# Five score banks in batch 0, weight chunks spread over eight pairs, and other orders on GpSimd, ScalarE and SyncE, in a fused attention and two-layer network

## The chip, the cores and the metric

The kernel runs on one core of one Trainium2 chip. The metric is the device time of one execution in microseconds. TensorE does the matmuls, VectorE and ScalarE read the results out of PSUM, GpSimd works on data in SBUF alone, and SyncE issues nearly all DMAs. PSUM has 8 banks of 512 f32 columns.

## What is computed

```python
B, H, S, D = (4, 8, 576, 64)
scores = scale * np.matmul(q, k.transpose(0, 1, 3, 2))
scores = np.where(causal, -1000000000.0, scores)
scores = scores - scores.max(-1, keepdims=True)
a = np.exp(scores)
a /= a.sum(-1, keepdims=True) + 1e-09
local = np.matmul(a, v)
q_p = phi(q)                       # phi(x) = where(x > 0, x, exp(x) - 1) + 1
mem_ret = np.einsum('bhsd,bhde->bhse', q_p, M_prev)
mem_norm = np.einsum('bhsd,bhd->bhs', q_p, z_prev)[..., None] + 1e-06
mem_out = mem_ret / mem_norm
g = 1.0 / (1.0 + np.exp(-beta))[None, :, None, None]
x = g * mem_out + (1 - g) * local  # to (2304, 512)
h = x @ w_in                       # 512 -> 2048
x = np.where(h >= 1, h, np.where(h <= -1, 0.0, (h + 1) ** 2 / 4)) @ w_out
h = x @ w2_in
out = (np.maximum(h, 0.0) + alpha * np.minimum(h, 0.0)) @ w2_out
```

## The kernel before

The work goes by 16 pairs of heads (`PAIRS`), four pairs a batch (`HP`), four batches. A pair's causal scores are nine tiles (`TILES`): for either head rows 0 to 127, 128 to 255, 256 to 383 with 128, 256 and 384 keys (tiles 0 to 5), then rows 384 to 511 (tiles 6 and 7, 512 keys), and tile 8, the "tail", which holds the last 64 rows of both heads with 576 keys. Every f32 operand of a score is split in a rounded part and a residual (`k_hi`/`k_lo`; `q_hl` holds the rounded q in its upper half of partitions and the residual in the lower), so a score takes two matmuls and a third that adds the mask (lines 694 to 704). The tail's mask, line 697, comes once for each pair.

All engines run one loop over p from -1 to 15, written out by hand, with semaphores between them. In loop p the second part of pair p and the first part of pair p + 1 are worked on, and the inputs of pair p + 2 are made ready:

- TensorE (`attend_tensor`): `scores`; `turn_prob` turns blocks of probabilities; `turn_phi` and `turn_tails` turn phi(q); `memory` and `values` are the products with M and v, in bank 5. The turns use banks 3 and 4. From pair 4 on `fill` puts matmuls of the first layer (line 168, into banks 6 and 7) between these, 12 for each of its steps n; n takes chunk f of `wa_hi`/`wa_lo`, four chunks in each pair from 4 to 7.
- Score tiles lie in banks 0, 1 and 2 (`BANK`, `TAIL_AT`). `FREED[i]` says how many tiles, counted from the pair's first, have to be normalised before tile i may be written.
- VectorE (`attend_vector`): `lows` is the row maximum, `normalise` scales a tile after its exp, `rest_of_x` makes the residual of the attention's result, `make_phi` makes phi(q), `make_norm` the memory's norm from GpSimd's product.
- ScalarE (`attend_scalar`): `exps`, copies of turned blocks out of PSUM (`prT_out`, `phi_out`, `tails_out`), rounding of k and q (`round_k`, `round_q`), `exp_neg`, and `filled`, which copies a finished first-layer tile for the spill.
- GpSimd (`attend_gpsimd`): `times_z` (phi times z, line 375), `scale_k` (385), `times_norm` (380), `negatives` (368), `rest_of_k` (390), `rest_of_q` (401), and `split_w`, which makes a chunk's rounded part (407) and residual (409).
- SyncE (`attend_sync`) issues the loads one after the other and waits in front of each until its buffer is free. There is one buffer for raw k, raw q, natural q and z, and there are two for raw weight chunks (`w_in_stage`, filled at line 302).

`chunks(p)` says which chunks are loaded and split in loop p: two each in loops 2 and 3, four each in loops 4 to 6.

After the last pair the rest of the first layer, its second matmul and the second layer follow, with TensorE busy nearly all the time.

Of the kernel before, what the change touches and what calls it, by code (L numbers as in the profile page):

```python
# [13 lines left out]
P = 128  # L14
# [15 lines left out]
BANK = [2, 0, 1, 2, 0, 1, 0, 2, 0]  # L30
TAIL_AT = 224
HALF_S = S // 2

FREED = [-1, 0, 0, 1, 2, 3, 5, 4, 7]
# [42 lines left out]
PAIRS_IN_PLACE = PAIRS  # L77
# [20 lines left out]
def fused_kernel(nc, qT_in, kT_in, q_nat_in, v_in_, m_in_, z_in_, beta, w1_in, w1_out, w2_in, w2_out, alpha, out):  # L98
# [4 lines left out]
    with top:  # L103
# [69 lines left out]
        with ExitStack() as ctx:  # L173
# [72 lines left out]
            def score(i):  # L246
                if i == NT - 1:
                    return flat[:, TAIL_AT:TAIL_AT + S]
                return psum[:, BANK[i], 0:KEYS[i]]


            def in_place(p):
                return p < PAIRS_IN_PLACE

            def exp_tile(p, i):
                return score(i) if in_place(p) else prob_tile(i)
# [17 lines left out]
            def chunks(p):  # L274
                return {2: (0, 2), 3: (2, 4), 4: (4, 8), 5: (8, 12), 6: (12, 16)}.get(p, (0, 0))

            def attend_sync(sp):
                def load_k(p):
                    after(sp, s_klo, p + 1)
                    sp.dma_start(k_raw[:], kT_in[p]).then_inc(s_k, 16)  # L280

                def load_q(p):
                    after(sp, s_qlo, p + 1)
                    sp.dma_start(q_raw[:], qT_in[p]).then_inc(s_q, 16)
# [18 lines left out]

                for a in range(2):
# [4 lines left out]
                sp.dma_start(beta_in[:, 0:H], beta.partition_broadcast(P)).then_inc(s_beta, 16)  # L309
                load_vm(0)  # L310
                load_k(1)
                load_q(1)
                load_q_nat(1)
# [3 lines left out]
                load_q_nat(2)  # L317
                for p in range(PAIRS):
# [3 lines left out]
                    if live(p + 2):  # L322
                        load_z(p + 2)
# [14 lines left out]
                    if live(p + 3):  # L338
                        load_q(p + 3)
                        load_q_nat(p + 3)  # L340

            def attend_gpsimd(pool):
# [27 lines left out]
                def times_z(p):  # L370
                    pool.wait_ge(s_z, 16 * (p + 1))
                    pool.wait_ge(s_phi, p + 1)
                    if p > 0:
                        pool.wait_ge(s_qlo, p + 2)
# [12 lines left out]
                def rest_of_k(p):  # L387
                    pool.wait_ge(s_ks, p)
                    after(pool, s_score, NT * (p - 1))
                    pool.tensor_tensor(k_lo[p % 2][:], k_raw[:], k_hi[p % 2][:].bitcast(F32), ALU.subtract)\  # L390
                        .then_inc(s_klo, 1)
# [23 lines left out]
                for p in range(-1, PAIRS):  # L415
                    first, last = chunks(p)
                    if live(p + 1):
                        times_z(p + 1)
                    if live(p + 2):
                        scale_k(p + 2)  # L420
                    for f in range(first, (first + last) // 2):
                        split_w(f)
                    if live(p + 1):
                        times_norm(p + 1)
                    if live(p + 2):
                        negatives(p + 2)
                        rest_of_k(p + 2)
                    for f in range((first + last) // 2, last):
                        split_w(f)
                    if live(p + 2):  # L430
                        if last:
                            pool.wait_ge(s_wlo, last)
                        rest_of_q(p + 2)

            def attend_scalar(act):
# [14 lines left out]
                def exps(p, i):  # L450
                    act.wait_ge(s_low, NT * p + i + 1)
                    if not in_place(p):
                        if i == 0 and p > 0:
                            act.wait_ge(s_turn, USE[2, p - 1] + 1)
                        if i == 6 and p > 0:
                            act.wait_ge(s_turn, USE["tail", p] + 1)
                    act.activation(exp_tile(p, i), score(i), ACT.Exp, bias=low[:, i:i + 1],  # L457
# [45 lines left out]

                for a in range(2):
# [4 lines left out]
                act.wait_ge(s_beta, 16)  # L509
                act.activation(beta_exp[:, 0:H], beta_in[:, 0:H], ACT.Exp, scale=-1.0).then_inc(s_gate, 1)  # L510
                exp_neg(0)
                act.wait_ge(s_zero, 1)
                for p in range(-1, PAIRS):
                    here, ahead, two_ahead = live(p), live(p + 1), live(p + 2)
                    if here:
# [4 lines left out]
                        exps(p, 8)  # L520
                        prT_out(p, 2)
# [3 lines left out]
                    if two_ahead:  # L525
# [712 lines left out]
```

## Time and profile before

| what | us |
|---|---|
| median of 3 runs | 1096.89 (1096.17 to 1097.07) |
| profiled execution | 1095.84 |
| its span | 1094.0 |
| TensorE busy | 1022.6 (93%) |
| VectorE busy | 562.2 (51%) |
| ScalarE busy | 443.1 (41%) |
| GpSimd busy | 254.6 (23%) |
| mean granted TensorE clock | 0.978 |

Busy shares are over the whole span, which holds stages with different limits. The pair loops take the first 400 us or so; only those are touched by the change. The rows below are from the profile's page and from closer looks at the trace of that one execution; times are microseconds from the span's start. An idle time in square brackets stands ahead of an instruction, with what ended it.

### The profile page before, as it was taken

To read this page: it belongs to the slowest core of one execution; us is meant where nothing else is said; L and a number is where in the kernel's file an instruction comes from. 1 tells how busy PE (TensorE), PEld (TensorE's weight loads), DVE (VectorE), ACT (ScalarE), POOL (GpSimd) and SP (SyncE) were. 2 spreads that over 40 slices of the span, in tenths; PEclk is the share of its full clock that TensorE was granted. 3 is DMA by queue.
4 is the path that set the end of the run, shared out by engine and by line. 5 is a ranking of instruction groups with operands and counts; after the bars stand their busy time and mean duration, and the time that the engine had idled before them with its cause. 6 is when DMAs were issued, how large, how long until landed. Compare 5 with 4: busy or idle time off the path is not lost.

```text
span 1094.0 us, 14468 instructions
## 1 busy us (share of the span) xinstructions
PE 1022.6 (93%) x5328; PEld 825.8 (75%) x5328; DVE 562.2 (51%) x1197; ACT 443.1 (41%) x915; POOL 254.6 (23%) x189
## 2 busy tenths in 40 slices
PE   3776888899999999989999998999999999999998
PEld 2554665677777778888888886888888888888897
DVE  6776544566666650016478767533443343443443
ACT  4574444466656644435456655321211211121111
POOL 6365564544434402400012211021000000000000
PEclk9888888899999999999999999999999999999999
DMA  5323344433444114634255533010100000010010
GB/s 179 105 85 105 114 140 152 132 114 114 154 139 141 66 49 139 199 107 126 59 164 154 165 103 108 25 54 20 39 1 1 18 22 1 1 39 1 1 39 20
DMA packets 49125, 92.70 MB, mean 85 GB/s; under 512 B 5536, under 2 KB 13728, under 8 KB 49056
## 3 DMA queue, kind: packets, MB, share of 16 engines
q1 hardware_dynamic: 49056, 91.78, 26.4%
q8 instruction: 43, 0.70, 0.3%
q14 instruction: 26, 0.21, 0.1%
HBM read 68.17 MB, written 23.59 MB: 84 GB/s over the span
## 4 chain that ended last, share of the span: by engine, by line
PE 76%; POOL 6%; DMA 6%; DVE 5%; ACT 3%; issue 2%; SPq 1%; ACTq 0%; POOLq 0%
PE psum L1040 18%; PE psum L1021 18%; PE psum L168 15%; PE psum L1018 14%; DMA h_in<-spill 3%; DMA w_in_stage<-in_w_in 3%; PE psum L711 2%; PE psum L701 2%; PE psum L760 2%; PE psum L753 2%; PE psum L694 1%; POOL q_hl L401 1%; POOL wa_lo L409 1%; DVE low L612 1%; POOL k_lo L390 1%
## 5 line engine op out<-in xcount | busy, mean ns | idle before, releaser
L929 ACT ACTIVATE g_hi<-h_in 128x512 fp32r<-128x512 f32 (+1 forms) x160 | 93.7, 586 | 341.4 <-PE psum L1021 266.8
L934 DVE TENSOR_TENSOR g_lo<-h_in,g_hi 128x512 fp32r<-128x512 f32 (+1 forms) x160 | 103.8, 649 | 153.3 <-ACT g_hi L929 153.0
L457 ACT ACTIVATE psum<-psum,low 128x128 f32<-128x128 f32 (+1 forms) x144 | 76.0, 528 | 136.1 <-DVE low L612 135.3
L168 PE MATMUL psum<-x_hi,wa_hi 128*128 128x512 f32 (+1 forms) x320 | 124.8, 390 | 4.5 <-ACT stage L140 4.5
L168 PE MATMUL psum<-x_lo,wa_hi 128*128 128x512 f32 (+1 forms) x320 | 127.5, 398 | 0.0
L1018 PE MATMUL psum<-g_hi,wb_hi 128*128 128x512 f32 (+1 forms) x320 | 118.8, 371 | 6.0 <-DVE g_lo L934 5.6
L168 PE MATMUL psum<-x_hi,wa_lo 128*128 128x512 f32 (+1 forms) x320 | 121.9, 381 | 0.0
L1018 PE MATMUL psum<-g_lo,wb_hi 128*128 128x512 f32 (+1 forms) x320 | 117.8, 368 | 0.0
L1018 PE MATMUL psum<-g_hi,wb_lo 128*128 128x512 f32 (+1 forms) x320 | 117.8, 368 | 0.0
L1040 PE MATMUL psum<-x_hi,wa_lo 128*128 128x512 f32 (+1 forms) x320 | 117.7, 368 | 0.0
L1040 PE MATMUL psum<-x_lo,wa_hi 128*128 128x512 f32 (+1 forms) x320 | 117.7, 368 | 0.0
L1040 PE MATMUL psum<-x_hi,wa_hi 128*128 128x512 f32 (+1 forms) x320 | 117.6, 368 | 0.0
L1021 PE MATMUL psum<-wb_hi,g_hi 128*128 128x512 f32 x288 | 112.2, 390 | 0.0
L1021 PE MATMUL psum<-wb_hi,g_lo 128*128 128x512 f32 x288 | 112.2, 390 | 0.0
L1021 PE MATMUL psum<-wb_lo,g_hi 128*128 128x512 f32 x288 | 112.0, 389 | 0.0
L1148 DVE TENSOR_SCALAR part<-psum,alpha_in 128x512 f32<-128x512 f32 (+1 forms) x80 | 55.7, 697 | 105.1 <-PE psum L1040 105.1
L612 DVE TENSOR_REDUCE low<-psum 128x1 f32<-128x128 f32 (+1 forms) x144 | 74.5, 518 | 66.8 <-PE psum L703 62.1
L629 DVE TENSOR_SCALAR prob<-psum,total_inv,rest 128x128 f32<-128x128 f32 (+1 forms) x144 | 92.2, 640 | 5.2
L911 DVE TENSOR_SCALAR part<-h_in 128x512 f32<-128x512 f32 (+1 forms) x80 | 48.1, 602 | 80.3 <-DMA h_in<-spill 80.1
L701 PE MATMUL psum<-k_hi,q_hl 128*128 128x128 f32 (+3 forms) x128 | 52.4, 410 | 36.6 <-DVE prob L629 29.8
L866 POOL TENSOR_TENSOR wb_lo<-w_stage,wb_hi 128x512 fp32r<-128x512 f32 x32 | 41.2, 1290 | 158.5 <-ACT wb_hi L862 158.5
L1018 PEld LDWEIGHTS psum<-g_hi,wb_hi 128*128 128x128 f32 x320 | 60.3, 188 | 19.8 <-issue 10.1
(99 smaller groups left out, 1887.6 us busy)
## 6 DMA issues: line engine op xcount, KB each, us to landing
spill<-stage SPq DMA_DIRECT2D x64, 256.0 KB, 3.3
h_in<-spill SPq DMA_DIRECT2D x64, 256.0 KB, 2.7
q_raw<-in_qT SPq DMA_DIRECT2D x15, 640.0 KB, 4.1
k_raw<-in_kT SPq DMA_DIRECT2D x15, 576.0 KB, 4.2
w_stage<-in_w_out SPq DMA_DIRECT2D x32, 256.0 KB, 2.9
q_nat<-in_q_nat SPq DMA_DIRECT2D x16, 320.0 KB, 4.0
v_nat<-in_v_nat SPq DMA_DIRECT2D x16, 320.0 KB, 4.5
w_in_stage<-in_w_in SPq DMA_DIRECT2D x16, 256.0 KB, 5.0
```

The costliest lines, as they stand in the source:

```text
L168: mm = pe.matmul(hid1(n), w[:, f, c * P:c * P + P], x[:, c, at:at + t], start=step == 0, stop=step == STEPS - 1)
L457: act.activation(exp_tile(p, i), score(i), ACT.Exp, bias=low[:, i:i + 1], accum_out=total[:, i:i + 1]).then_inc(s_exp, 1)
L612: dve.tensor_reduce(low[:, i:i + 1], score(i), AX.X, ALU.max, negate=True).then_inc(s_low, 1)
L629: dve.tensor_scalar(prob_tile(i), exp_tile(p, i), total_inv[:, i:i + 1], column, ALU.mult, ALU.mult).then_inc(s_scaled, 1)
L701: pe.matmul(score(i), q_hl[par][:, a, t * P:t * P + P], k[:, a, 0:KEYS[i]], start=n == 0, stop=False)
L911: dve.tensor_scalar(part[:, n % 2, 0:t], h_in[:, n % H_RING, 0:t], -1.0, 1.0, ALU.max, ALU.min)\
L929: act.activation(g_hi[:, n % G_RING, 0:t], h_in[:, n % H_RING, 0:t], ACT.Copy).then_inc(s_ghi, 1)
L934: dve.tensor_tensor(g_lo[:, n % G_RING, 0:t], h_in[:, n % H_RING, 0:t], g_hi[:, n % G_RING, 0:t].bitcast(F32), ALU.subtract).then_inc(s_gl ...
L1018: mm = pe.matmul(psum[:, 4 * (k % 2) + m, 0:t], w[:, f, cols], g, start=f == 0 and i == 0, stop=f == FT - 1 and i == 2)
L1021: mm = pe.matmul(psum[:, m, :], g[:, cols], w[:, f, :], start=f == 0 and i == 0, stop=f == FT - 1 and i == 2)
L1040: mm = pe.matmul(hid2(n), w[:, f, c * P:c * P + P], x[:, c, 0:t], start=c == 0 and i == 0, stop=c == KC - 1 and i == 2)
L1148: dve.tensor_scalar(part[:, n % 2, 0:t], hid2(n), 0.0, alpha_in[:, f:f + 1], ALU.min, ALU.mult)\
```

## The change

- Pairs 0 to 3 use five banks for the first eight score tiles, `BANK5` = 2, 0, 1, 6, 7, 2, 0, 1, and the tail lies in banks 6 and 7, with `FREED5`. The later pairs keep the old three banks.
- Two chunks of weights are loaded and split in each of loops -1 to 6.
- GpSimd: `split_w` of the first chunk stands right behind `times_z`, ahead of `scale_k`; `rest_of_k` ahead of `negatives`; the residuals of k and q are each made in two instructions, one for each head, with a wait between the two of q.
- ScalarE: `round_k` comes before the third block's copy, `exp_neg` after the second x is rounded.
- VectorE: `make_phi` moves from the end of the loop before to behind `normalise(p, 6)`, `make_norm` behind `rest_of_x(p, 0)`.
- SyncE: natural q is loaded one loop later, ahead of z; beta comes first of all, v and M of pair 0 after the k of pair 1.
- TensorE: only the sixth tile of pair 0 moves, ahead of `turn_phi(0)`. A pair's first score waits for one head's residuals, and its fourth for the other's.

```diff
+BANK5 = [2, 0, 1, 6, 7, 2, 0, 1]
+BANK3 = [2, 0, 1, 2, 0, 1, 0, 2]
+TAIL5_AT = 6 * 512 + 224
+FREED5 = [-3, -2, -1, 0, 0, 1, 2, 3, 5]
+FREED3 = [-1, 0, 0, 1, 2, 3, 5, 4, 7]
...
             def chunks(p):
-                return {2: (0, 2), 3: (2, 4), 4: (4, 8), 5: (8, 12), 6: (12, 16)}.get(p, (0, 0))
+                return (2 * p + 2, 2 * p + 4) if -1 <= p < FT // 2 - 1 else (0, 0)
...
                 def rest_of_q(p):
                     pool.wait_ge(s_qhi, p + 2)
-                    pool.wait_ge(s_klo, p + 2)
-                    pool.tensor_tensor(q_hl[p % 2][D:P], q_raw[D:P], q_hl[p % 2][D:P].bitcast(F32), ALU.subtract)\
-                        .then_inc(s_qlo, 1)
+                    pool.wait_ge(s_neg, p + 1)
+                    for a in range(2):
+                        if a:
+                            pool.wait_ge(s_qlo, 2 * p + 1)
+                        pool.tensor_tensor(q_hl[p % 2][D:P, a], q_raw[D:P, a], q_hl[p % 2][D:P, a].bitcast(F32),
+                                           ALU.subtract).then_inc(s_qlo, 1)
...
                         times_z(p + 1)
+                    if first < last:
+                        split_w(first)
                     if live(p + 2):
                         scale_k(p + 2)
-                    for f in range(first, (first + last) // 2):
-                        split_w(f)
                     if live(p + 1):
                         times_norm(p + 1)
                     if live(p + 2):
+                        rest_of_k(p + 2)
                         negatives(p + 2)
-                        rest_of_k(p + 2)
-                    for f in range((first + last) // 2, last):
-                        split_w(f)
+                    if first < last:
+                        split_w(first + 1)
+                        pool.wait_ge(s_wlo, last)
                     if live(p + 2):
-                        if last:
-                            pool.wait_ge(s_wlo, last)
                         rest_of_q(p + 2)
...
                         prT_out(p, 1)
                         exps(p, 8)
+                    if two_ahead:
+                        round_k(p + 2)
+                    if here:
                         prT_out(p, 2)
...
                     if here:
                         lows(p, 7)
                         normalise(p, 6)
                         if ahead:
-                            make_norm(p + 1)
+                            make_phi(p + 1)
                         lows(p, 8)
...
-                    freed = NT * p + FREED[i]
-                    after(pe, s_scaled if in_place((freed - 1) // NT) else s_exp, freed)
+                    after(pe, s_scaled, NT * p + (FREED5 if p < HP else FREED3)[i])
```

GpSimd's row in one loop with chunks. Before, in loop 3 (`phi,z_row` is `times_z`, `wa_hi` and `wa_lo` are `split_w`):

```order
L375 TENSOR_TENSOR expneg<-phi,z_row 128x640 [waits s_qlo,s_phi,s_z]
L385 TENSOR_SCALAR k_raw<-k_raw 128x1152 [waits s_khi]
L407 CAST wa_hi<-w_in_stage 128x512 [waits s_wstage0]
L409 TENSOR_TENSOR wa_lo<-w_in_stage,wa_hi 128x512 [waits s_whi]
L380 TENSOR_TENSOR phi<-phi,norm_gate 128x640 [waits s_norm]
L368 TENSOR_SCALAR expneg<-q_nat 128x640 [waits s_norm,s_qn]
L390 TENSOR_TENSOR k_lo1<-k_raw,k_hi1 128x1152 [waits s_score,s_ks]
L407 CAST wa_hi<-w_in_stage 128x512 [waits s_wstage1]
L409 TENSOR_TENSOR wa_lo<-w_in_stage,wa_hi 128x512 [waits s_whi]
L401 TENSOR_TENSOR q_hl1<-q_raw,q_hl1 64x1280 [waits s_klo,s_qhi,s_wlo]
```

And now, in loop 1, as in every loop up to 6:

```order
L378 TENSOR_TENSOR expneg<-phi,z_row 128x640 [waits s_qlo,s_phi,s_z]
L414 CAST wa_hi<-w_in_stage 128x512 [waits s_wstage0]
L416 TENSOR_TENSOR wa_lo<-w_in_stage,wa_hi 128x512 [waits s_whi]
L388 TENSOR_SCALAR k_raw<-k_raw 128x1152 [waits s_khi]
L383 TENSOR_TENSOR phi<-phi,norm_gate 128x640 [waits s_norm]
L394 TENSOR_TENSOR k_lo1<-k_raw,k_hi1 128x576 [waits s_score,s_ks]
L394 TENSOR_TENSOR k_lo1<-k_raw,k_hi1 128x576
L371 TENSOR_SCALAR expneg<-q_nat 128x640 [waits s_norm,s_qn]
L414 CAST wa_hi<-w_in_stage 128x512 [waits s_wstage1]
L416 TENSOR_TENSOR wa_lo<-w_in_stage,wa_hi 128x512 [waits s_whi]
L408 TENSOR_TENSOR q_hl1<-q_raw,q_hl1 64x640 [waits s_neg,s_qhi,s_wlo]
L408 TENSOR_TENSOR q_hl1<-q_raw,q_hl1 64x640 [waits s_qlo]
```

The first chunk has moved ahead of the scaling of k, and the wait for `s_khi` with it behind.

SyncE's queue around the chunks of a loop, before (loop 3):

```order
L297 DMA m_diag<-in_m_diag 128x128 [waits s_av]
L298 DMA v_nat<-in_v_nat 128x640
L292 DMA z_row<-in_z 128x128 [waits s_phiz]
L302 DMA w_in_stage<-in_w_in 128x512 [waits s_wlo]
L280 DMA k_raw<-in_kT 128x1152 [waits s_klo]
L302 DMA w_in_stage<-in_w_in 128x512 [waits s_wlo]
L284 DMA q_raw<-in_qT 128x1280 [waits s_qlo]
L288 DMA q_nat<-in_q_nat 128x640 [waits s_phi]
```

And now (loop 1):

```order
L299 DMA m_diag<-in_m_diag 128x128 [waits s_av]
L300 DMA v_nat<-in_v_nat 128x640
L290 DMA q_nat<-in_q_nat 128x640 [waits s_phi]
L294 DMA z_row<-in_z 128x128 [waits s_phiz]
L304 DMA w_in_stage<-in_w_in 128x512 [waits s_wlo]
L282 DMA k_raw<-in_kT 128x1152 [waits s_klo]
L304 DMA w_in_stage<-in_w_in 128x512 [waits s_wlo]
L286 DMA q_raw<-in_qT 128x1280 [waits s_qlo]
```

Natural q has moved to the front; the chunk stands behind z, whose row waits for the z product (`s_phiz`), in both.

VectorE between tile 6 and the tail, before (`norm<-expneg` is the first instruction of `make_norm`, and waits for `s_phiz`):

```order
L629 TENSOR_SCALAR prob<-psum,total_inv,rest 128x512 [waits s_turn,s_inv]
L598 TENSOR_REDUCE norm<-expneg 128x10 [waits s_phiz]
L601 TENSOR_SCALAR norm_eps<-norm 128x10 [waits s_norm]
L603 RECIPROCAL norm_inv<-norm_eps 128x10 [waits s_norm]
L605 TENSOR_TENSOR norm_gate<-norm_inv,gate 128x10 [waits s_norm]
L612 TENSOR_REDUCE low<-psum 128x1 [waits s_score]
```

And now:

```order
L629 TENSOR_SCALAR prob<-psum,total_inv,rest 128x512 [waits s_turn,s_inv]
L589 SCALAR_TENSOR_TENSOR phi<-q_nat,expneg 128x640 [waits s_turn,s_expneg]
L613 TENSOR_REDUCE low<-psum 128x1 [waits s_score]
L621 TENSOR_SCALAR total_eps<-total 128x1 [waits s_exp]
L623 RECIPROCAL total_inv<-total_eps 128x1 [waits s_inv]
```

The wait for GpSimd's product no longer stands ahead of the tail's maximum; phi, which waits for ScalarE's `s_expneg`, does.

## Rows read from the trace of the kernel before

**Rows 1.** The profile's page: span, and share of each engine in the chain

```profile
span 1094.0 us, 14468 instructions
...
PE 76%; POOL 6%; DMA 6%; DVE 5%; ACT 3%; issue 2%; SPq 1%; ACTq 0%; POOLq 0%
```

**Rows 2.** Stretches: length; busy us (count) by engine; clock, DMA share, GB/s

```profile
29.95:50.36 20.41, 15.87 (x101) 11.23 (x100) 14.88 (x43) 12.69 (x32) 10.15 (x6) 0.87 0.33 101
...
90.59:115.26 24.67, 18.11 (x110) 12.74 (x110) 15.12 (x43) 12.90 (x32) 13.97 (x11) 0.87 0.31 104
...
207.26:238.14 30.88, 26.13 (x149) 19.15 (x148) 16.44 (x47) 14.96 (x36) 14.13 (x8) 0.89 0.48 153
238.14:261.76 23.62, 23.62 (x150) 18.14 (x149) 15.32 (x44) 14.97 (x36) 10.24 (x6) 1.00 0.42 127
```

**Rows 3.** Waits of TensorE, 0 to 400 us: total, times, longest

```profile
PE psum L701 <- DVE prob L629: 29.8, 14, 5.0
```

**Rows 4.** Timeline, VectorE, loop 3: start, duration, instruction, idle before

```profile
93.53 0.82 DVE L598 TENSOR_REDUCE norm<-expneg 128x10 f32<-128x640 f32 x1 [4.45 <-POOL expneg L375]
```

**Rows 5.** Timeline, GpSimd, loop 3 and the start of loop 4

```profile
91.97 1.53 POOL L375 TENSOR_TENSOR expneg<-phi,z_row 128x640 f32<-128x640 f32 x1 [0.17 <-POOL q_hl L401]
99.69 1.15 POOL L385 TENSOR_SCALAR k_raw<-k_raw 128x1152 f32<-128x1152 f32 x1 [6.19 <-ACT k_hi L448]
100.78 0.61 POOL L407 CAST wa_hi<-w_in_stage 128x512 fp32r<-128x512 f32 x1
...
102.72 1.25 POOL L380 TENSOR_TENSOR phi<-phi,norm_gate 128x640 f32<-128x640 f32 x1
...
104.74 2.63 POOL L390 TENSOR_TENSOR k_lo<-k_raw,k_hi 128x1152 fp32r<-128x1152 f32 x1
111.39 0.61 POOL L407 CAST wa_hi<-w_in_stage 128x512 fp32r<-128x512 f32 x1 [4.02 <-DMA w_in_stage<-in_w_in]
...
113.45 2.93 POOL L401 TENSOR_TENSOR q_hl<-q_raw,q_hl 64x1280 fp32r<-64x1280 f32 x1
116.55 1.55 POOL L375 TENSOR_TENSOR expneg<-phi,z_row 128x640 f32<-128x640 f32 x1 [0.17 <-POOL q_hl L401]
```

**Rows 6.** Timeline, SyncE's queue, loop 3; landing of the chunk of 94.09

```profile
91.82 0.33 SPq L284 DMA_DIRECT2D q_raw<-in_qT  x1
...
94.09 0.43 SPq L302 DMA_DIRECT2D w_in_stage<-in_w_in  x1
...
DMA to landing us min/median/max: 4.9/4.9/4.9
```

**Rows 7.** Timeline, GpSimd and VectorE, around 21 us

```profile
21.23 2.90 POOL L401 TENSOR_TENSOR q_hl<-q_raw,q_hl 64x1280 fp32r<-64x1280 f32 x1
21.45 3.36 DVE L588 SCALAR_TENSOR_TENSOR phi<-q_nat,expneg 128x640 f32<-128x640 f32 x1
```

**Rows 8.** Timeline, GpSimd, first product of loop 0

```profile
24.94 1.53 POOL L375 TENSOR_TENSOR expneg<-phi,z_row 128x640 f32<-128x640 f32 x1 [0.81 <-DVE phi L588]
```

**Rows 9.** Loop 5: queue, landing of the chunk of 149.63, GpSimd's later rows

```profile
146.86 0.33 SPq L284 DMA_DIRECT2D q_raw<-in_qT  x1
...
149.63 0.95 SPq L302 DMA_DIRECT2D w_in_stage<-in_w_in  x2
...
DMA to landing us min/median/max: 6.8/6.8/6.8
...
171.73 0.61 POOL L407 CAST wa_hi<-w_in_stage 128x512 fp32r<-128x512 f32 x1 [6.69 <-DMA w_in_stage<-in_w_in]
...
178.81 1.53 POOL L375 TENSOR_TENSOR expneg<-phi,z_row 128x640 f32<-128x640 f32 x1 [0.17 <-POOL q_hl L401]
```

**Rows 10.** Timeline, TensorE, turn of phi in loop 9

```profile
274.23 0.60 PE L721 MATMUL psum<-ident,phi 128*128 128x128 f32 x4
```

**Rows 11.** Stretches, as rows 2: the same work behind a stand and without

```profile
214.76:238.14 23.38, 23.37 (x134) 17.28 (x135) 13.36 (x39) 13.74 (x34) 10.24 (x6) 0.90 0.47 152
264.05:285.39 21.34, 21.34 (x136) 16.29 (x135) 13.36 (x39) 13.70 (x34) 10.24 (x6) 1.00 0.45 143
```

More of the change, by code:

```diff
@@ L244, in fused_kernel, with tail_at, bank, score @@
             s_turn_sb = sem("s_turn_sb")
-            def score(i):
-                if i == NT - 1:
[L248 to L256, printed above, removed]
+            def tail_at(p):
+                return TAIL5_AT if p < HP else TAIL3_AT
+            def bank(p, i):
+                return (BANK5 if p < HP else BANK3)[i]
+            def score(p, i):
+                if i == NT - 1:
+                    return flat[:, tail_at(p):tail_at(p) + S]
+                return psum[:, bank(p, i), 0:KEYS[i]]
             def prob_tile(i):
@@ L308, in attend_sync @@
                 load_z(0)
-                sp.dma_start(beta_in[:, 0:H], beta.partition_broadcast(P)).then_inc(s_beta, 16)
+                load_k(1)
                 load_vm(0)
-                load_k(1)
                 load_q(1)
+                for f in range(*chunks(-1)):
+                    load_w(f)
                 load_q_nat(1)
@@ L451, in exps @@
                     act.wait_ge(s_low, NT * p + i + 1)
[L452 to L457, printed above, removed]
+                    act.activation(score(p, i), score(p, i), ACT.Exp, bias=low[:, i:i + 1],
                                    accum_out=total[:, i:i + 1]).then_inc(s_exp, 1)
@@ L555, in attend_scalar @@
                         round_x(p, 1)
+                    if two_ahead:
+                        exp_neg(p + 2)
                     if ahead:
@@ L636, in rest_of_x @@
                                       x_hi[:, p % HP, at:at + n].bitcast(F32), ALU.subtract).then_inc(s_xlo, 1)
+                make_gate()
                 rest_of_first_q(0)
                 rest_of_first_q(1)
-                make_gate()
-                make_phi(0)
                 for p in range(-1, PAIRS):
-                    here, ahead, two_ahead = live(p), live(p + 1), live(p + 2)
+                    here, ahead = live(p), live(p + 1)
                     if here:
@@ L656, in attend_vector @@
                     if ahead:
+                        if here:
+                            make_norm(p + 1)
                         lows(p + 1, 1)
+                        if not here:
+                            make_phi(p + 1)
                         for i in range(2, 6):
@@ L665, in attend_vector @@
                         rest_of_x(p, 1)
-                    if two_ahead:
-                        make_phi(p + 2)
                     if ahead:
@@ L700, in scores @@
                         for n, k in enumerate((k_hi[par], k_lo[par])):
-                            pe.matmul(score(i), q_hl[par][:, a, t * P:t * P + P], k[:, a, 0:KEYS[i]],
+                            pe.matmul(score(p, i), q_hl[par][:, a, t * P:t * P + P], k[:, a, 0:KEYS[i]],
                                       start=n == 0, stop=False)
-                        pe.matmul(psum[:, BANK[i], t * P:t * P + P], ident16[:], hide16[:],
+                        pe.matmul(psum[:, bank(p, i), t * P:t * P + P], ident16[:], hide16[:],
                                   start=False, stop=True).then_inc(s_score, 1)
@@ L762, in values @@
                     mm.then_inc(s_av, 1)
-                for i in range(5):
+                for i in range(6):
                     scores(0, i)
@@ L767, in attend_tensor @@
                 turn_tails(-1)
-                scores(0, 5)
                 scores(0, 6)
```

55 lines of the change are left out of this document (24 added, 31 removed).

## The prediction, made before the changed kernel had run

> **What bounds the kernel now.** I read the page first, for what ends last over the whole span: TensorE is on 76% of the chain, and GpSimd and DMA, which move no matmul, still have 12% of it [rows 1]. So some stretch is not TensorE's. The table of stretches shows which. I cut it at the causal mask of each pair's tail scores (line 697), one per pair, at 29.95 us for pair 0, then 50.36, 69.82, 90.59, 115.26, 145.42, 175.99, 207.26, 238.14 and 261.76 us. "Loop p" is pass p of the pair loop. From 238.14 on TensorE is busy all of a 23.62 us stretch at a granted clock of 1.00, and each later pair takes the same: nothing but TensorE's own work sets the time there. The stretches before it that hold the same work take 30 to 31 us; 90.59 to 115.26, with no feed matmuls in it, takes 24.67, and the pair that starts at 29.95, also without feed, 20.41 [rows 2]. The four long ones from 115.26 to 238.14 lose 122.9 - 4 x 23.62 = 28.4 us against the steady pair. That is the most that loops 4 to 7 can give.
>
> What TensorE waits for is a score bank: 29.8 us on scores whose bank VectorE has yet to free [rows 3]. VectorE in turn stands 4.45 us at `make_norm` for GpSimd's phi times z [rows 4], and GpSimd comes to that product late because its loop is long: in loop 3 the product starts at 91.97 and again, after the q residual of 113.45, at 116.55. Inside that loop GpSimd stands for the weight chunk's load, 4.02 us before the cast at 111.39 [rows 5]. So with chunks in the loop the circle runs z product, norm, tail scores, exp, rounding of k, k residual, load of the chunk, q residual, z product.
>
> **The orders.** The change cuts that circle at `make_norm`: VectorE no longer stands for GpSimd between tile 6 and the tail, and k is rounded before the third block of transposes. The five banks take the bank waits of batch 0 away; by FREED5 a score waits for a tile that lies at least four back, where it was two for the tail and the first blocks. Taken alone these edits leave VectorE's own work, about 15 us of a loop [rows 2], below what follows. The cost of banks, of the moved `make_phi` and `make_norm` and of the earlier rounding is therefore nothing so long as GpSimd is later; what would show if that cover went is rival B.
>
> **The new circle on GpSimd.** Chunks now stand in loops -1 to 6, two each. In a loop GpSimd does the z product, then at once the first chunk; but SP issues that chunk's load behind the z row of two pairs on, which waits for this same z product. In the old order the scaling of k stood between, and its wait (until 99.69) hid the load. The second chunk's load stands behind the k load, which waits for the k residual, as before. So both loads are now exposed in every loop. I count one loop from Q, the issue of q_raw at the end of the q residual (91.82 in loop 3) [rows 5, 6]:
> - the chunk's load is issued at 94.09 and lands 4.9 us later, at 98.99: Q + 7.17. The same loads stand ahead of it in the new order, so I take it as it is;
> - first chunk, 1.94 (100.78 to 102.72): 9.11. Scaling of k, 1.09: 10.20. Norm product, 1.25 and a gap of 0.09: 11.54;
> - k residual, 2.63 and 0.15 for being two instructions: 14.3. The negatives (0.7) now lie in the wait for the second chunk, 4.02 from the end of the k residual to 111.39: 18.3;
> - second chunk, 2.06: 20.4. q residual, 2.93 and 0.15 for its two halves: 23.5.
> To this comes `make_phi`. Its one long case is 3.36 us against 0.82 elsewhere, and it lay beside a q residual of 2.90 us: it ended 0.7 us after that one [rows 7]. From the turn of phi to `make_phi` VectorE now has some 8.5 to 9 us of work (the rest of three tiles, both of the last lows, the second x), and GpSimd from the end of its norm product to the start of the q residual has 9: the two meet. Each shift costs GpSimd 0 to 0.8 us; I take 0.5. A loop is 24.0 us.
> The Trainium skill ("SBUF — State Buffer", section "SBUF: two separate sides") says that VectorE with two SBUF inputs and GpSimd hold one port pair exclusively for a whole instruction; this trace's 3.36 us agrees. By it the halved q residual lets `make_phi` in after 1.5 us at most, and GpSimd pays the whole 0.8: 24.3 us for a loop.
>
> **Start.** In loop -1 the old z product of pair 1 starts at 24.94 [rows 8]. Now k of pair 1 is rounded before the first exp, which waits for its load, and two chunks are added. From the old start, moved 0.5 us by beta's load in front: first chunk landed at about 15.5, split to 17.5, scaling 18.6, norm product 19.9, k residual 22.7, negatives 23.5, chunk 25.4, q residual 28.5, `make_phi` 0.5: about 29.1, 4.2 later. Between the ends: 27.5 if the loads land 1.5 earlier, 30.
>
> **Loops 0 to 3**, four of 24.0: the z product of pair 5 starts at 125.2 where it was at 116.55. So batch 0 loses here, in spite of its banks, some 8.6 us at that mark. (It gained in loops 2 and 3 by TensorE's side, and lost more in loops 0 and 1, which had no chunk and took 19 to 21 us.)
>
> **Loops 4 to 6.** GpSimd's circle has one thing more: spills in front of the chunks on the same queue. In loop 5 a chunk issued 2.77 us after Q landed 6.8 us later, Q + 9.6, and the second pair was waited for 6.69 us [rows 9]. There is one chunk less in each burst now: 256 KB, 0.6 us at the rate at which the bursts land. Loop 4 has the spill in the second burst alone: 24.6. Loop 5: 1.8 more on the first load: 26.4. So the z product of pair 7 starts at 125.2 + 24.6 + 26.4 = 176.2, where it was at 178.81. TensorE's turn of phi of pair 7 waits for the norm product: 176.2 + 8.85 + 1.94 + 1.09 + 1.34 = 189.4. From that turn to the tail mark TensorE has 11.16 us of work at full clock (274.23 to 285.39, the next mark) [rows 10, 11]. TensorE has then stood about 3 us. After the 4.75 us stand before 214.76 the work from there to 238.14 took 23.38 us at a granted clock of 0.90, and the same work 21.34 at 1.00 [rows 11]; of these 2.04 I take 1.5. Tail mark of pair 7: 202.1, was 207.26.
>
> **Loop 7** has no chunks, so TensorE sets it: 23.62. Tail mark of pair 8 at 225.7 in place of 238.14: 12.4 us gained. After it I see no change: TensorE fills each pair, the third block of transposes leaves ScalarE 1.15 us later yet about 0.2 us before TensorE asks for it; if that is missed, it costs up to 0.3 us in eight loops. The profiled execution is 1095.84 us (span 1094.0 and 1.84 around it), 1.05 below the median. 1095.84 - 12.4 = 1083.4, and in terms of the median 1084.5; I say 1084.
>
> **Rivals.** A is the sum above. Its unknowns: the landing of the exposed loads (each 0.6 either way, seven loops deep, though not all in one direction), the start (1.5), the meeting of `make_phi` (0 to 0.8 for six loops). That makes 1077 to 1092.
> B: GpSimd is not the bound, as the loads are hidden or land sooner, by 2.5 us or more in a loop. Then loops 0 to 3 take 21 us or less, and the tail mark of pair 4 stays at about 115; loops 4 to 7 take 23.62 each: pair 8 at 209.5, 28.6 us gained, 1068. For it speaks that all of the change's moves shorten the circle on VectorE and ScalarE. Against it speaks the queue's order, which is plain in the code.
> C, the slower side: the two exposed loads land in every loop as late as the latest ones seen, first at Q + 9.6 and second after 6.69 [rows 9]. A loop of batch 0 is then 24.0 + 2.4 + 2.7 = 29.1 us, four of them cost 20 us more than in A, loops 4 and 5 another 7: about 1111. It decides at 12.4 / 6 = 2.1 us more a loop, over the six that lie between the start and pair 7. Against it: without a spill no load took so long.
> D, that nothing measurable changes: loads about 2 us a loop later than in A, 1095 to 1099.
>
> **Numbers.** A 0.62, B 0.22, C 0.10, D 0.06. The measurement tells about 0.2% (2.2 us) from no change: faster 0.84, same 0.06, slower 0.10. The range takes A and half the way to B and to C: 1071 to 1095.
>
> **What would show it.** In the new profile: GpSimd idle twice in each of loops 0 to 6 with the chunk's load as releaser, about 5.5 us before the first cast and 3.3 before the second; z products 24 us apart in batch 0, the one of pair 5 near 125; TensorE waiting for GpSimd's phi (the turn of phi), and hardly for a score bank; tail marks near 202 and 226 for pairs 7 and 8, then 23.62 apart. I am wrong in the ring if the casts wait under 3 us or the products are 21 apart; wrong in the end if marks after pair 8 are over 23.8 apart; and wrong in the mechanism if TensorE's waits in loops 0 to 3 still name VectorE's tiles.

## The result, and the profile after

| what | before | after |
|---|---|---|
| median | 1096.13 us (1093.43 to 1097.07, 8 runs) | 1093.02 us (1089.58 to 1094.07, 8 runs) |
| ratio after/before | | 0.9966, 95% interval 0.9950 to 0.9982 |
| profiled execution | 1095.84 us | 1089.58 us |
| its span | 1094.0 us | 1087.8 us |
| tail mark of pair 8 | 238.14 us | 234.71 us |
| tail mark of pair 15, the last | 403.52 us | 400.07 us |

The change makes the kernel 0.34% faster, 3 us and not 12. The prediction had the sign and, as the rows below show, the mechanism; it had the gain three to four times too large.

The stretches between tail marks, as in [rows 2] (length; busy us and count of TensorE, its weight loads, VectorE, ScalarE, GpSimd; granted clock; DMA share; GB/s):

```profile
28.29:52.15 23.86, 14.40 (x101) 11.35 (x100) 14.49 (x42) 12.28 (x30) 13.74 (x12) 0.86 0.33 109
52.15:76.29 24.14, 15.98 (x101) 12.26 (x100) 15.41 (x44) 13.13 (x32) 14.08 (x13) 0.79 0.33 107
76.29:100.84 24.55, 15.46 (x101) 11.58 (x99) 16.00 (x44) 13.12 (x32) 14.71 (x13) 0.86 0.32 105
100.84:127.58 26.74, 17.88 (x111) 13.06 (x110) 18.36 (x47) 14.39 (x35) 16.95 (x15) 0.87 0.29 97
127.58:153.21 25.63, 23.85 (x150) 18.07 (x149) 16.24 (x44) 15.08 (x36) 13.43 (x12) 1.00 0.42 131
153.21:183.25 30.04, 26.03 (x150) 19.85 (x149) 15.73 (x44) 15.07 (x36) 16.94 (x14) 0.89 0.39 121
183.25:211.08 27.83, 25.43 (x149) 19.39 (x148) 15.78 (x43) 15.07 (x36) 14.24 (x13) 0.94 0.42 130
211.08:234.71 23.63, 23.63 (x149) 18.15 (x148) 15.51 (x44) 14.97 (x36) 12.59 (x10) 1.00 0.57 176
```

Batch 0 has become slower: the stretch that took 20.41 us takes 23.86, and the four up to the mark of pair 4 take 99.3 us together, where they took 85.3. The mark of pair 4 stands at 127.58, 12.3 us later than before, in spite of five score banks. The four behind it take 107.1 us, where they took 122.9. The difference of the two is the gain, with 1.7 us from an earlier first mark: -13.98 + 15.75 + 1.66 = 3.43 us. From pair 7's mark on each pair takes 23.62 or 23.63 us; in the kernel before that pace began one pair later, at pair 8's mark [rows 2]. The two long stretches, 30.04 and 27.83 us, hold more than waits: TensorE is busy for 26.03 and 25.43 us in them, at a granted clock of 0.89 and 0.94, and for 23.63 us at 1.00 in the stretch behind.

Who waits for whom, 0 to 245 us (total, times, longest), against [rows 3]; the first line is of the kernel before:

```profile
POOL wa_hi L407 <- DMA w_in_stage<-in_w_in: 27.6, 7, 6.7
```

```profile
POOL wa_hi L414 <- DMA w_in_stage<-in_w_in: 77.9, 15, 7.7
...
PE psum L722 <- POOL phi L383: 32.3, 8, 6.5
...
PE psum L702 <- DVE prob L629: 8.9, 3, 3.9
```

GpSimd's waits for chunk loads have gone from 27.6 us to 77.9. TensorE's waits for score tiles on this line have gone from 29.8 us to 8.9; it now waits 32.3 us for GpSimd's normalised phi, at the place that the prediction named. Most of the wait was moved from VectorE's tiles to GpSimd's product. Of the 8.9 us, 5.0 lie in loop 3 (two waits, at 105.70 and 113.43), whose new tiles are those of pair 4 and so lie in three banks again.

GpSimd's timeline of loop 0, against [rows 5]:

```profile
31.25 1.54 POOL L378 TENSOR_TENSOR expneg<-phi,z_row 128x640 f32<-128x640 f32 x1 [0.17 <-POOL q_hl L408]
38.82 0.61 POOL L414 CAST wa_hi<-w_in_stage 128x512 fp32r<-128x512 f32 x1 [6.03 <-DMA w_in_stage<-in_w_in]
...
40.86 1.15 POOL L388 TENSOR_SCALAR k_raw<-k_raw 128x1152 f32<-128x1152 f32 x1
41.97 1.26 POOL L383 TENSOR_TENSOR phi<-phi,norm_gate 128x640 f32<-128x640 f32 x1
43.19 2.77 POOL L394 TENSOR_TENSOR k_lo<-k_raw,k_hi 128x576 fp32r<-128x576 f32 x2
46.04 0.72 POOL L371 TENSOR_SCALAR expneg<-q_nat 128x640 f32<-128x640 f32 x1
50.27 0.61 POOL L414 CAST wa_hi<-w_in_stage 128x512 fp32r<-128x512 f32 x1 [3.51 <-DMA w_in_stage<-in_w_in]
...
52.33 3.62 POOL L408 TENSOR_TENSOR q_hl<-q_raw,q_hl 64x640 fp32r<-64x640 f32 x2
56.12 1.54 POOL L378 TENSOR_TENSOR expneg<-phi,z_row 128x640 f32<-128x640 f32 x1 [0.17 <-POOL q_hl L408]
```

One product to the next takes 24.87 us, of which 9.5 are the two waits for loads. Nothing else idles GpSimd but 0.17 us at the product. The wait for the rounded k, 6.19 us in loop 3 of the old order, where it hid the first load [rows 5], is gone from this loop, and the load is exposed in its place. SyncE's queue in the same loop, against [rows 6]:

```profile
31.11 0.33 SPq L286 DMA_DIRECT2D q_raw<-in_qT  x1
...
32.91 0.43 SPq L294 DMA_DIRECT2D z_row<-in_z  x1
33.38 0.43 SPq L304 DMA_DIRECT2D w_in_stage<-in_w_in  x1
45.98 0.33 SPq L282 DMA_DIRECT2D k_raw<-in_kT  x1
46.35 0.43 SPq L304 DMA_DIRECT2D w_in_stage<-in_w_in  x1
```

The first chunk's load follows the z row, the second the k load. The first is issued 2.27 us behind q, as in [rows 6], and lands after 5.4 us where that one took 4.9.

The mark of the last pair comes 3.45 us earlier, and the profiled span is 6.2 us shorter. The other 2.8 us fall behind the pair loops, for the most part in these stretches:

```profile
496.60:596.60 100.00, 98.33 (x521) 84.55 (x520) 69.07 (x134) 54.94 (x98) 10.89 (x9) 1.00 0.40 124
596.60:696.60 100.00, 97.38 (x424) 78.75 (x424) 67.20 (x97) 52.95 (x81) 17.55 (x14) 1.00 0.35 108
```

The stretches of before that answer to them, 500 to 600 and 600 to 700 us, have TensorE busy 97.36 and 96.66 us, 1.7 less in all. The change touches no instruction there. The runs of the changed kernel lie from 1089.6 to 1090.0 (three) and from 1092.8 to 1094.1 (five), so the profiled one is among its shortest, and I count this part as variation from run to run; no experiment was made on it.

### The profile page after: what moved, and what is told of

It reads as the page before. It is cut to its first block, busy times and chain, and to the rows that moved or that the text cites. A ratio compares the mean times of both kernels' runs of the same rounds, so it can differ in the third digit from the quotient of the medians.

```text
span 1087.8 us, 14513 instructions
## 1 busy us (share of the span) xinstructions
PE 1014.7 (93%) x5328; PEld 826.2 (76%) x5328; DVE 562.8 (52%) x1197; ACT 443.9 (41%) x915; POOL 263.3 (24%) x219
## 4 chain that ended last, share of the span: by engine, by line
PE 75%; DMA 10%; POOL 8%; issue 2%; SPq 2%; DVE 2%; ACT 1%; ACTq 0%; POOLq 0%
PE psum L1040 18%; PE psum L1021 18%; PE psum L171 15%; PE psum L1018 13%; DMA w_in_stage<-in_w_in 7%; DMA h_in<-spill 3%; POOL q_hl L408 2%; PE psum L712 2%; PE psum L702 2%; POOL k_lo L394 2%; POOL wa_lo L416 2%; PE psum L761 1%; PE psum L754 1%; PE psum L695 1%; PE psum L744 1%
## 5 line engine op out<-in xcount | busy, mean ns | idle before, releaser
L917 ACT ACTIVATE part<-part,half_col 128x512 f32<-128x512 f32 (+1 forms) x80 | 54.1, 676 | 47.1 <-DVE part L911 46.2
```

Of the source, the lines that this page charges most:

```text
L917: act.activation(u, u, ACT.Square, bias=half_col[:, 0:1], scale=0.5).then_inc(s_square, 1)
```

## The experiments

Theory R is the prediction's own: GpSimd's loop, with two exposed loads in it, sets loops 0 to 6. Its rival V says that VectorE's and TensorE's chain of tiles sets them, and the waits for loads only fill time that is free anyway. All medians below are of comparisons with the kernel before on the same chip; the ratio is the one to trust across groups.

### Take the exposed loads out

```diff
                 load_k(2)
+                load_w(2)
+                load_w(3)
                 load_q(2)
                 for p in range(PAIRS):
-                    first, last = chunks(p)
+                    first, last = chunks(p + 1)
...
-                    for f in range(first, (first + last) // 2):
-                        load_w(f)
...
                         load_k(p + 3)
+                    if first < last:
+                        load_w(first)
                     if p >= 4:
                         spill_h(sp, 4 * (p - 4) + 1)
-                    for f in range((first + last) // 2, last):
-                        load_w(f)
+                    if first < last:
+                        load_w(first + 1)
```

> The changed kernel, but SyncE issues both chunks of the next loop a loop earlier: behind the k load and ahead of the q load, so that no chunk's load waits for the z product of its own loop. Theory R (GpSimd's circle with two exposed chunk loads, 5.6 to 7.7 and 3.3 to 5.4 us, sets loops 0 to 6): both waits vanish, a loop of GpSimd shrinks from 24.6 to about 15.5 us, batch 0 then goes at 17 to 20 us a loop by VectorE and TensorE, loops 4 to 7 at TensorE's 23.62; the tail mark of pair 8 falls from 234.7 to 195 to 203, and the time from 1093 to 1054 to 1062. Rival V (VectorE's and TensorE's tiles set the loops, the waits on loads are filler): under 5 us gained, 1088 or more.

Measured: 1061.27 us (1060.06 to 1063.0), ratio 0.9674 (0.9652 to 0.9697). No instruction of a compute engine was touched, and the buffers are the same two; only the place of 14 of the 16 chunk loads in SyncE's queue differs. In its trace the casts follow the products at once, and the product now waits for phi on VectorE (two loops of GpSimd, rows of the product and of the casts):

```profile
49.80 1.53 POOL L380 TENSOR_TENSOR expneg<-phi,z_row 128x640 f32<-128x640 f32 x1 [1.61 <-DVE phi L591]
51.27 0.61 POOL L416 CAST wa_hi<-w_in_stage 128x512 fp32r<-128x512 f32 x1
...
62.40 0.61 POOL L416 CAST wa_hi<-w_in_stage 128x512 fp32r<-128x512 f32 x1
...
64.45 3.21 POOL L410 TENSOR_TENSOR q_hl<-q_raw,q_hl 64x640 fp32r<-64x640 f32 x2
69.28 1.53 POOL L380 TENSOR_TENSOR expneg<-phi,z_row 128x640 f32<-128x640 f32 x1 [1.62 <-DVE phi L591]
```

and the stretches between its tail marks:

```profile
47.84:67.32 19.48, 13.89 (x102) 10.75 (x100) 14.85 (x44) 12.90 (x32) 14.18 (x13) 0.91 0.41 132
67.32:87.63 20.31, 13.88 (x101) 10.62 (x100) 14.86 (x44) 12.90 (x32) 14.47 (x13) 0.92 0.41 129
...
110.27:133.89 23.62, 23.62 (x150) 18.15 (x149) 15.32 (x43) 14.96 (x36) 14.24 (x13) 1.00 0.51 173
```

Batch 0 goes at 19.5 to 20.3 us a pair and at 22.6 in its last, above the 17 to 20 expected, and from the mark of pair 4 on, 110.27, TensorE is busy all the time at a clock of 1.00. The mark of pair 8 falls to 204.77, a little outside the 195 to 203 expected, and 30 us before the changed kernel's. V is out: it allowed less than 5.

### Only the first load

```diff
+                    if last and chunks(p + 1)[1]:
+                        load_w(last)
```

This stands behind the second chunk's load, and the first chunk's own load is dropped from behind z; chunk 2 is loaded ahead of the q of pair 2.

> The changed kernel with only the first chunk of a loop loaded a loop earlier (behind the second chunk of the loop before); the second stays behind the k load. Theory R: the wait of 5.6 to 7.7 us goes, the one of 3.3 to 5.4 stays, so GpSimd's loop is 24.6 - 5.8 = 18.8 us in batch 0 and 21 in loops 4 to 6, under TensorE's 23.62: nearly all of what loads_early brought, 1061 to 1066. If each exposed load counted by itself (no other bound close by), 5.8 of 9.3 us a loop would come back, 20 of 32 us: 1072 to 1074.

Measured: 1065.83 us (1063.97 to 1066.65), ratio 0.9711 (0.9692 to 0.9731). Of 74 us of exposed waits in loops 0 to 6 the first loads have 44; with these taken away, 28 of the 32 us come back, by the ratios. The second wait is still there in full, 3.4 to 6.5 us (the end of loop 1's second chunk, then loop 2's):

```profile
68.54 1.28 POOL L417 TENSOR_TENSOR wa_lo<-w_in_stage,wa_hi 128x512 fp32r<-128x512 f32 x1
...
88.50 0.61 POOL L415 CAST wa_hi<-w_in_stage 128x512 fp32r<-128x512 f32 x1 [3.67 <-DMA w_in_stage<-in_w_in]
89.20 1.29 POOL L417 TENSOR_TENSOR wa_lo<-w_in_stage,wa_hi 128x512 fp32r<-128x512 f32 x1
90.57 3.60 POOL L409 TENSOR_TENSOR q_hl<-q_raw,q_hl 64x640 fp32r<-64x640 f32 x2
94.34 1.54 POOL L379 TENSOR_TENSOR expneg<-phi,z_row 128x640 f32<-128x640 f32 x1 [0.17 <-POOL q_hl L409]
```

GpSimd's loop is 20.7 to 21.9 us in loops 1 to 4, longer than the 18.8 and 21 expected, since GpSimd now also stands for VectorE's norm (0.70 us in loop 1, 1.69 in loop 2) and, in loops 0 and 1, 4.9 and 5.1 us for the second chunk. In loop 4 it is below TensorE's 23.62 and costs nothing there, and TensorE's marks are 23.6 us apart from pair 4's on. A loop is worth what it is longer than the next bound; the first few microseconds off it are worth most.

### What the banks are worth

```diff
-                return (BANK5 if p < HP else BANK3)[i]
+                return BANK3[i]
```

and likewise the tail's place and `FREED3` for all pairs, first in the changed kernel, then together with the early loads.

> The changed kernel with the old three banks and the old FREED in batch 0 too. Theory R: the banks lie behind GpSimd's waits, so the time stays within 3 us of 1093 and z products stay 24 to 25 us apart. Rival V: TensorE is held by banks again in four loops, 3 us or more each: 1100 to 1108.

Measured: 1094.08 us (1090.29 to 1096.87, 9 runs), ratio 0.9966 (0.9950 to 0.9983), the same as with five banks. TensorE's waits for freed banks came back, 18.0 us before tiles 0 to 7 and 7.2 before the tails over the pair loops, and its waits for phi fell from 32.3 us to 22.4. The medians show no cost, as the prediction said when it put the banks at nothing. The profiled execution has the mark of pair 8 3.0 us later (237.66), as GpSimd's product of pair 7 is 2.9 us later; 1.1 of that is the first load of loop 5, which was waited for 8.16 us and not 7.07. So a cost of a microsecond or two isn't excluded.

> Early chunk loads as in loads_early, with three banks in batch 0. Theory R: with GpSimd's cover gone the banks show: TensorE waits for freed banks some 2 to 5 us in each loop of batch 0, VectorE some 1 to 3, so this is 4 to 12 us slower than loads_early, and still 25 us or more faster than the changed kernel. Rival V: equal to three_banks.

Measured: 1064.39 us (1063.08 to 1067.8), ratio 0.9706 (0.9680 to 0.9733), 3.1 us above loads_early and with overlapping intervals. I expected 4 to 12: with the loads out of the way the banks are worth about 3 us by the medians, and the marks of pair 8 are 1.1 us apart (205.88 and 204.77). Why so little was not tested; VectorE's 15 us of work a loop, with the waits on ScalarE between, may be the next bound in both.

### What spreading alone does, and what the orders do

```diff
-                return {2: (0, 2), 3: (2, 4), 4: (4, 8), 5: (8, 12), 6: (12, 16)}.get(p, (0, 0))
+                return (2 * p + 2, 2 * p + 4) if -1 <= p < FT // 2 - 1 else (0, 0)
```

in the kernel before, with `load_w(0)` and `load_w(1)` behind the q of pair 1.

> The kernel before, with only the chunks spread: two in each of loops -1 to 6, in the old places on GpSimd and SyncE. Theory R: loops 0 and 1 slow down from about 20 to the 24.6 us that loop 3 took with two chunks, loops 4 to 6 fall from 31 to about 27 by two chunks of 1.95 us and some load time less; +9 and -12: 1090 to 1098. If the other orders of the change (not the spread) were what makes it 3 us faster, this is not faster than before at all.

Measured: 1090.75 us (1089.67 to 1099.43, 7 runs), ratio 0.9956 (0.9930 to 0.9982). Spreading alone does all that the whole change does, within the intervals. In this kernel the scaling of k still waits for ScalarE, which hides the first load, and the second is exposed:

```profile
52.23 1.53 POOL L377 TENSOR_TENSOR expneg<-phi,z_row 128x640 f32<-128x640 f32 x1 [0.17 <-POOL q_hl L403]
...
61.05 0.61 POOL L409 CAST wa_hi<-w_in_stage 128x512 fp32r<-128x512 f32 x1
...
72.38 0.82 POOL L409 CAST wa_hi<-w_in_stage 128x512 fp32r<-128x512 f32 x1 [4.73 <-DMA w_in_stage<-in_w_in]
...
74.63 2.91 POOL L403 TENSOR_TENSOR q_hl<-q_raw,q_hl 64x1280 fp32r<-64x1280 f32 x1
77.71 1.53 POOL L377 TENSOR_TENSOR expneg<-phi,z_row 128x640 f32<-128x640 f32 x1 [0.17 <-POOL q_hl L403]
```

25.5 us from product to product, and 24.7 in the same loop of the changed kernel: what the new orders take off the circle through the norm and the tail goes nearly all to a load.

> The kernel before with the chunks spread and both loads a loop earlier, but none of the new orders on GpSimd, ScalarE and VectorE and no five banks. Theory R: GpSimd's loop loses its waits for loads (4.3 to 6.7 us in seven loops) but keeps the circle through the norm, the tail's exp and the rounding of k; that circle is then some 20 to 21 us in batch 0 and at or below TensorE's 23.62 in loops 4 to 6: 1062 to 1070, the new orders worth up to 8 us. Rival: the new orders are what makes room for the gain, without them 1080 or more.

The edit on top is the same as in loads_early. Measured: 1071.03 us (1066.92 to 1072.35), ratio 0.9755 (0.9728 to 0.9781), a little above the 1062 to 1070 of R and far under the rival's 1080. So of the 36 us that loads_early is below the kernel before, 27 come with the spread and the early loads and 9 with the other orders and banks, by the ratios. Those 9 show only once the loads are hidden: without that, the spread alone (0.9956) and the whole change (0.9966) are the same. Early loads with the old uneven chunks were not tried.

### The terms that were mis-sized

> The changed kernel with each chunk's load issued ahead of the spill that stood between it and the z row or the k load; this touches loops 4 to 6 alone. Theory S (the spill's 256 KB in front of a chunk is what made the second wait of loops 4 to 6 5.2 to 5.4 us in place of 3.3 to 3.8, and the first of loops 5 and 6 7.1 to 7.7 in place of 5.6 to 6.0): second waits fall by 1 to 2 us in three loops, first waits by 1 to 1.5 in two: 3 to 6 us faster, 1087 to 1090. Rival: the loads are late there because all DMA traffic shares its time with the spills, whichever is issued first: within 1.5 us of the changed kernel.

```diff
+                    for f in range(first, (first + last) // 2):
+                        load_w(f)
                     if p >= 5:
                         spill_h(sp, 4 * (p - 4) - 1)
-                    for f in range(first, (first + last) // 2):
-                        load_w(f)
```

and likewise for the second chunk. Measured: 1088.07 us (1086.45 to 1091.27), ratio 0.9936 (0.9912 to 0.9959); the changed kernel's is 0.9966, and the intervals overlap, so the traces have to tell. The second cast of loop 5 in the changed kernel, and here:

```profile
178.62 0.61 POOL L414 CAST wa_hi<-w_in_stage 128x512 fp32r<-128x512 f32 x1 [5.29 <-DMA w_in_stage<-in_w_in]
```

```profile
177.31 0.61 POOL L414 CAST wa_hi<-w_in_stage 128x512 fp32r<-128x512 f32 x1 [4.57 <-DMA w_in_stage<-in_w_in]
```

In loops 4 to 6 the second waits fall from 5.40, 5.29 and 5.22 to 4.65, 4.57 and 4.34, and the first ones of loops 5 and 6 from 7.07 and 7.71 to 6.87 and 6.74. The mark of pair 8 moves by 3.9, from 234.71 to 230.85. The turn of pair 7's phi, which sets it, comes only 2.25 us earlier (196.03 against 198.28). The rest is TensorE's: from that turn to the mark of pair 7 it takes 11.21 us at a granted clock of 1.00 here, and 12.80 at 0.87 in the changed kernel, where it had stood 2.40 us before the turn and not 1.36. So the place of a spill in the queue is worth 0.7 to 0.9 us to the second load, less than the 1 to 2 expected, and 0.2 and 1.0 to the first loads of loops 5 and 6, where 1 to 1.5 were expected. The second waits are still a microsecond over those of batch 0; whether that lies in other traffic or in the spills behind was not told apart.

> The changed kernel with the first two chunks loaded ahead of v, M and q of pair 1, directly behind the k of pair 1. The cast of chunk 0 then starts at about 13.7 us and not 17.5; the norm product of pair 0 can't start before the norm is there, about 19 us in place of 20.7. Theory R: GpSimd's whole chain from there to loop 6 moves by 1.5 to 2 us and with it the end: 1090.5 to 1092. If something else paced batch 0, nothing changes.

```diff
                 load_k(1)
+                for f in range(*chunks(-1)):
+                    load_w(f)
                 load_vm(0)
                 load_q(1)
-                for f in range(*chunks(-1)):
-                    load_w(f)
```

Measured: 1090.26 us (1088.66 to 1091.15), ratio 0.9946 (0.9925 to 0.9967), just under the 1090.5 to 1092 expected; the interval overlaps the changed kernel's. The profiled executions don't show a gain: the product of pair 1 starts 2.5 us earlier (28.76), that of pair 5 still 1.9 (127.78), and then the second chunk of loop 4 is waited for 6.94 us in place of 5.40, and pair 8's mark is 234.70 as before. One load that lands late, and a first wait of loop 5 that is 0.5 us longer, take back what the start gave. Whether this is a rule of that loop or the luck of one execution stays open.

```profile
127.78 1.56 POOL L378 TENSOR_TENSOR expneg<-phi,z_row 128x640 f32<-128x640 f32 x1 [0.17 <-POOL q_hl L408]
...
150.85 0.76 POOL L414 CAST wa_hi<-w_in_stage 128x512 fp32r<-128x512 f32 x1 [6.94 <-DMA w_in_stage<-in_w_in]
```

> The changed kernel, with the q residual of a pair as one instruction instead of two with a wait between. Theory R: the pair took 3.62 us where one took 2.90, as phi on VectorE comes in between; as one it takes 2.9 to 3.0, the z product still waits for phi, which is now held until the residual ends: phi 0.8 us later than the residual's end, so a loop is as long as before or up to 0.3 us longer or shorter: 1090 to 1095. If the halving itself (its wait and second start) cost 0.6 us a loop without giving anything back, this is 4 us faster: 1087 to 1090.

```diff
-                    for a in range(2):
-                        if a:
-                            pool.wait_ge(s_qlo, 2 * p + 1)
-                        pool.tensor_tensor(q_hl[p % 2][D:P, a], q_raw[D:P, a], q_hl[p % 2][D:P, a].bitcast(F32),
-                                           ALU.subtract).then_inc(s_qlo, 1)
+                    pool.tensor_tensor(q_hl[p % 2][D:P], q_raw[D:P], q_hl[p % 2][D:P].bitcast(F32),
+                                       ALU.subtract).then_inc(s_qlo, 2)
```

Measured: 1090.76 us (1088.73 to 1092.66), ratio 0.9944 (0.9925 to 0.9963). The mark of pair 8 is 2.6 us earlier (232.09). The median lies at the lower end of the 1090 to 1095 of R, the ratio puts it 2.4 us under the changed kernel, and the intervals overlap, so the time doesn't settle it. What the traces do settle is the meeting with phi. Two halves of the residual with phi elsewhere take 3.21 us (loads_early, above), and with phi between them 3.62 (the changed kernel, 52.33). VectorE's phi of that same moment, in the changed kernel and beside a single residual here:

```profile
77.30 1.98 DVE L589 SCALAR_TENSOR_TENSOR phi<-q_nat,expneg 128x640 f32<-128x640 f32 x1
```

```profile
77.26 3.03 DVE L586 SCALAR_TENSOR_TENSOR phi<-q_nat,expneg 128x640 f32<-128x640 f32 x1
```

Alone it takes 0.82. So the halving does let VectorE in earlier. The traces show no gain from it: from pair 1's product to pair 5's the loops take 24.3 us each with the single residual and 24.6 with the halves.

### The best of it together

> Both chunk loads a loop earlier, the first two chunks loaded first at the start, and the q residual in one instruction: the three pieces that helped or might help, together. Theory R: against loads_early (1061.3) the start gives at most 2 us, since loop 0 is still GpSimd's there; the single q residual gives under 1, as GpSimd waits for phi in those loops: 1058.5 to 1061.

Measured: 1062.83 us (1058.35 to 1065.49), ratio 0.9693 (0.9662 to 0.9724), no better than loads_early (0.9674) and above the 1058.5 to 1061 expected, with a wider spread. Its profiled execution has the product of pair 1 2.7 us earlier (28.55 against 31.26) and a span 2.6 us shorter (1056.6 against 1059.2), but the medians don't show it. The version to keep is loads_early: 3.3% faster than the kernel before.

## Why the prediction was right in kind and wrong in size

- **What bounds the kernel before**: borne out. With the chunks spread and loaded early, in the old orders, the kernel before is 27 us faster, and its marks are 23.62 us apart from pair 5's on, the pace that [rows 2] showed as TensorE's own.
- **The new circle, its members**: right. GpSimd stands before each of the 16 casts but one, the releaser is the chunk's load, and TensorE waits at the turn of phi. The waits in loops 0 to 3 are 5.6 to 6.0 us before the first cast and 3.3 to 3.8 before the second, against 5.5 and 3.3. The banks gain nothing under it that the medians show: three_banks.
- **Batch 0 loses, loops 4 to 7 gain, loop 7 at TensorE's pace**: right, and the stretch behind the turn of phi too (12.8 us from the turn at 198.28 to pair 7's mark at 211.08, against 11.16 + 1.5). The loss of batch 0, at the product of pair 5, is 13.2 us in place of 8.6.
- **The size**: wrong, by 9.0 us at pair 8's mark (234.71 against 225.7). The steps that failed are the terms of the exposed loads. The product of pair 7 starts at 184.52, not at 176.2, and these 8.3 us are:
  - the start, 2.1. The prediction let chunk 0 land at about 15.5 and shows no row for it. It is issued at 10.90 and lands 6.6 us later, and is cast at 17.50. With these two loads moved up (start_chunks_first) it is cast at 13.58, and the product of pair 1 starts 2.5 us earlier.
  - the first four loops, 2.4: 24.6 us each in place of 24.0. On average the first cast comes 7.34 us behind the product in place of 7.02, and the second 4.28 us behind the k residual in place of 4.02. The q residual with its meeting takes 3.6, as forecast.
  - loops 4 and 5, 3.8: 27.07 and 27.75 us in place of 24.6 and 26.4. This is the largest single miss, and it is the step "Loop 4 has the spill in the second burst alone: 24.6". It put that spill at 0.6 us over loop 3's 4.02. The second cast came 6.2 and 6.1 us behind the k residual, 1.8 to 1.9 over batch 0. The trace of the kernel before already had this in its own loops 4 to 6:

```profile
86.86 0.61 POOL L407 CAST wa_hi<-w_in_stage 128x512 fp32r<-128x512 f32 x1 [4.28 <-DMA w_in_stage<-in_w_in]
...
139.44 0.61 POOL L407 CAST wa_hi<-w_in_stage 128x512 fp32r<-128x512 f32 x1 [5.50 <-DMA w_in_stage<-in_w_in]
...
202.71 0.61 POOL L407 CAST wa_hi<-w_in_stage 128x512 fp32r<-128x512 f32 x1 [5.79 <-DMA w_in_stage<-in_w_in]
```

  With 4.02 of loop 3 and 6.69 of loop 5 [rows 5, 9] that is 4.15 us on average without a spill in front and 6.0 with one. The chunk less in the burst took nothing off: the waits are 6.2, 6.1 and 6.0 with one chunk and were 5.5, 6.7 and 5.8 with two. Of the 1.8 us that such a second load costs, moving it ahead of the spill gives back 0.7 to 0.9 (chunks_ahead_of_spills); what makes the rest stays open. The first load of loop 4 was 0.8 later than forecast too, and that of loop 5 0.2 earlier.
- **The rest of the 9.0 us**: 0.7 lie between the product of pair 7 and the marks. The first cast of loop 6 comes 0.4 later behind its product than forecast, the turn of phi 0.1 and the mark behind it 0.1.
- **The range and rival C**: I wrote that the errors of the loads lay "though not all in one direction". All but one, the first load of loop 5, lay in one direction, since the rows that I took were the shortest of their kind: 4.9 us to landing for the first load in loop 3, where the same sequence of loads took 5.5 in loop 4, and 4.02 for the second in loop 3, where loop 2 had 4.28. C put its whole price at 29.1 us a loop, and its point of decision at 2.1 us more; the truth was 0.6 more in each loop of batch 0 and 2.5 and 1.35 more in loops 4 and 5. With the late start that was enough to take back three quarters of a 12 us gain. The measured 1093.0 lies inside the range of 1071 to 1095, but outside the 1077 to 1092 given for A.
- **The port**: the trace agrees with the Trainium skill's rule on the shared port pair ("SBUF — State Buffer", "SBUF: two separate sides"): phi beside GpSimd took 1.98 and 3.03 us in place of 0.82. The prediction took from the rule that GpSimd would pay 0.8 a loop; it paid 0.4 (3.62 against 3.21 with phi elsewhere). The halves alone take 3.21 where one instruction takes 2.90, so some 0.3 us between them were empty already, and phi seems to have used these; no run shows this by itself.

## What to carry to other kernels

When work is moved on one engine, look on which transfer its first instruction waits, and what that transfer's issue waits for: here a load was chained behind the very instruction it was to follow, and shifting 14 loads in the queue, without a byte more of buffer, was worth ten times the change. Follow every circle to its end before costing its members, and remember that a circle of seven turns adds up a misjudged load seven times: take such a load at the middle of the rows seen, and where the old trace has the very loops in question, from those, not from another loop with an estimate on top. And before work is spread to even out an engine, check that the stretches it is moved into have a slack as long as the work and its transfer.

## What was not expected of the hardware

- A chunk of 256 KB that is issued at the same place of the same sequence of loads landed after 5.4, 4.9, 5.3 and 5.0 us in loops 0 to 3 of one execution (changed kernel, first chunk). A chunk behind a k load and a spill landed after 5.3 in loop 4, where it had taken 4.6 in loop 4 of the kernel before, and after 5.2 in loop 5, where it had taken 5.8. The bytes ahead in the queue didn't predict the landing to better than half a microsecond to a whole one.
- A GpSimd instruction of 2.9 us took 3.2 when it was split in two with a wait between.
